# The gate's columns spread by TensorE, queries' tables made on ScalarE, and two chunks' gate products moved to VectorE and GpSimd

### What is the reference?

```python
# attention with a decaying state, per head (gamma depends on the head)
for t in range(S):
    state = gamma * state + einsum('bhd,bhe->bhde', k[:, :, t], v[:, :, t])
    y[:, :, t] = scale * einsum('bhd,bhde->bhe', q[:, :, t], state)
x = y.transpose(0, 2, 1, 3).reshape(N, D)
# routing: pairs (token, expert) in order of falling logit, an expert takes at most N // E tokens
logits = x @ w_gate
...
h = np.maximum(x[mask] @ w1[e], 0.0); out[mask] = h @ w2[e]
# dense layer
h = out @ w_in
return (softplus(h)) @ w_out
```

### What was edited?

- The gate's columns come as one load of 16 KB onto one partition. TensorE spreads each of the eight columns of 512 over the partitions by a product with a row of ones, in two PSUM banks in turn, and ScalarE copies each back into `gate_cols`. The products stand between the first scores and outputs; 46 of the 70 dummy products (`keep_busy`) go.
- Of the queries' tables only that of c = 1 is loaded. ScalarE makes each next one from the one before, by a factor per partition (`per_chunk`).
- Chunks 0 and 1 have their gate products on VectorE and GpSimd like the others; only chunk 23 keeps them on TensorE.
- ScalarE copies the turned rows of chunk 23 before it sums the products of chunk 22, not after.
- The mask comes as two loads with a semaphore each; the load of the small constants has its own semaphore, later in the queue, and VectorE makes `before` and `lane` after the third chunk's masks, not ahead of all masks.

```diff
@@ -45,7 +45,9 @@
     ktab = gamma[:, None] ** -np.arange(S, dtype=np.float64)
     ktab = ktab.reshape(H, n_chunk, P).transpose(2, 1, 0)
     n_tile = B * n_chunk
+    per_chunk = np.repeat(gamma ** P, Dh).reshape(n_pair, 2 * Dh).T
     small = {
+        "per_chunk": per_chunk,
         "ident": np.eye(P),
         "before": (i[:, None] < i[None, :]).astype(float),
         "lane": np.broadcast_to(i + 1.0, (P, P)),
...
@@ -165,13 +167,14 @@
         RING = 4
         X_RING = 3
         assert X_RING == RING - 1
-        GATE_ON_PE = (0, 1, NT - 1)
-
-        ld_mask = sem("ld_mask")
+        GATE_ON_PE = (NT - 1,)
+
+        ld_mask = [sem(f"ld_mask{i}") for i in range(2)]
+        ld_ktab = sem("ld_ktab")
         ld_const = sem("ld_const")
         ld_gate = sem("ld_gate")
-        ld_qtab = [sem(f"ld_qtab{c}") for c in range(NCH)]
+        ld_qtab = sem("ld_qtab")
         ld_qk = [sem(f"ld_qk{i}") for i in range(RING)]
         ld_kv = [sem(f"ld_kv{i}") for i in range(RING)]
         st_rows = [sem(f"st_rows{i}") for i in range(3)]
...
@@ -269,6 +277,8 @@
         row = sbuf(attn, "row", [P, 3, D])
         unused = sbuf(attn, "unused", [P, 2, D])
         product = sbuf(attn, "product", [P, 2, D])
+
+        one_row = unused[0:1, 0, 0:P]
         attn.close()
 
         masked_l = sbuf(ctx, "masked_l", [P, E, NT])
...
@@ -495,20 +505,18 @@
                     chunk_read(w, n - RING)
                 e.dma_start(chunk[:, n % RING, CH // 2:CH], qkv[n, :, CH // 2:CH]).then_inc(ld_kv[n % RING], 16)
 
-            def load_qtab(c):
-                e.dma_start(qtab[:, c], c_qtab.rearrange("p (c a b) -> p c a b", c=NCH, a=NPAIR)[:, c]).then_inc(ld_qtab[c], 16)
-
             load_qk(0)
-            e.dma_start(mask[:], c_mask.rearrange("p (a b) -> p a b", a=2)).then_inc(ld_mask, 16)
+            e.dma_start(gate_cols[0:1].rearrange("p e d -> p (e d)"), gate_c.partition_broadcast(1)).then_inc(ld_gate, 16)
+            for half in range(2):
+                e.dma_start(mask[:, half], c_mask.rearrange("p (a b) -> p a b", a=2)[:, half]).then_inc(ld_mask[half], 16)
             load_qk(1)
             load_kv(0)
-            e.dma_start(ktab[:], c_ktab.rearrange("p (a b) -> p a b", a=NCH)).then_inc(ld_const, 16)
+            e.dma_start(ktab[:], c_ktab.rearrange("p (a b) -> p a b", a=NCH)).then_inc(ld_ktab, 16)
+            e.dma_start(qtab[:, 1], c_qtab.rearrange("p (c a b) -> p c a b", c=NCH, a=NPAIR)[:, 1]).then_inc(ld_qtab, 16)
             e.dma_start(small[:], c_small).then_inc(ld_const, 16)
-            e.dma_start(gate_rows[:], gate).then_inc(ld_const, 16)
-            load_qtab(1)
             load_kv(1)
             load_qk(2)
-            load_qtab(2)
+            e.dma_start(gate_rows[:], gate).then_inc(ld_const, 16)
             load_kv(2)
             def load_raw(n, src):
                 e.dma_start(w_raw[:, n % X_RING, :], src).then_inc(ld_raw[n % X_RING], 16)
...
@@ -521,12 +529,8 @@
                 if n + RING - 1 < NT:
                     load_qk(n + RING - 1)
                     load_kv(n + RING - 1)
-                    if n + RING - 1 < NCH:
-                        load_qtab(n + RING - 1)
                 elif n < NT:
                     load_raw(n - (NT - RING + 1), w_mlp[FM - 1 - (n - (NT - RING + 1))])
-                if n == 0:
-                    e.dma_start(gate_cols[:].rearrange("p e d -> p (e d)"), gate_c.partition_broadcast(P)).then_inc(ld_gate, 16)
             for n in range(RING - 1, KEPT):
                 w.wait_ge(kept_summed, 2 * (n - X_RING + 1))
                 load_raw(n, w_mlp[FM - 1 - n])
...
@@ -579,6 +583,8 @@
                 y_bank = Y_BANKS[n % 3]
                 w.wait_ge(masked, 2 * (n + 1))
                 w.wait_ge(ld_kv[n % RING], 16 * (n // RING + 1))
+                if n < 3:
+                    w.wait_ge(gate_kept, (0, E - 1, E)[n])
                 if n >= 3:
                     w.wait_ge(row_out, n - 2)
                     logits_read(w, n - 3)
...
@@ -618,14 +624,25 @@
                     mm = e.matmul(psum[:, bank, 0:E], rowT[:, n % 2, k, :], gate_rows[:, k, :], start=k == 0, stop=k == KD - 1)
                 mm.then_inc(gate_summed, 1)
 
-            keep_busy(30, Y_BANKS[2])
+            def spread_gate(xs):
+                w.wait_ge(ld_gate, 16)
+                for x in xs:
+                    w.wait_ge(one_row_set, 1)
+                    if x >= 2:
+                        w.wait_ge(gate_kept, x - 1)
+                    e.matmul(psum[:, Y_BANKS[1 + x % 2], :], one_row, gate_cols[0:1, x, :], start=True, stop=True).then_inc(gate_spread, 1)
+
+            keep_busy(24, Y_BANKS[2])
+            spread_gate((0, 1))
             for n in range(NT + 3):
                 if n < NT:
                     scores(n)
                     if n < 2:
-                        keep_busy(20, Y_BANKS[2])
+                        spread_gate((2 + 2 * n, 3 + 2 * n))
                 if 1 <= n <= NT:
                     outputs(n - 1)
+                    if n == 1:
+                        spread_gate((E - 2, E - 1))
                 if n - 3 in GATE_ON_PE:
                     gate_product(n - 3)
                 if n - 2 in GATE_ON_PE:
...
@@ -839,10 +856,42 @@
                 w.wait_ge(kept_summed, m + 1)
                 e.copy(kept_half(m)[2], psum[:, kept_bank(m), :]).then_inc(kept_split, 1)
 
-            dots = 0
+            def next_table(c):
+
+                if c == 2:
+                    w.wait_ge(ld_qtab, 16)
+                    w.wait_ge(ld_const, 32)
+                else:
+                    w.wait_ge(qtab_made, NPAIR * (c - 2))
+                for a in range(NPAIR):
+                    e.activation(qtab[:, c, a, :], qtab[:, c - 1, a, :], ACT.Copy,
+                                 scale=per_chunk[:, a:a + 1]).then_inc(qtab_made, 1)
+
+            def keep_gate(x):
+
+                w.wait_ge(gate_spread, x + 1)
+                e.copy(gate_cols[:, x, :], psum[:, Y_BANKS[1 + x % 2], :]).then_inc(gate_kept, 1)
+
+            def keep_dots(m):
+                n_dve = E - pool_experts(m)
+                for x in range(n_dve, E):
+                    i = (x - n_dve) % 2
+                    made_dots[0] += 1
+                    w.wait_ge(products, made_dots[0])
+                    e.activation(product[:, i], product[:, i], ACT.Copy, accum_out=logits[:, x, m:m + 1]).then_inc(act_dots, 1)
+
+            made_dots = [0]
+            for x in range(E - 2):
+                keep_gate(x)
+            next_table(2)
             for n in range(NT + 3):
                 if 1 <= n <= NT:
                     keep_rows(n - 1)
+                if n == 1:
+                    keep_gate(E - 2)
+                    keep_gate(E - 1)
+                if 1 <= n <= NCH - 3:
+                    next_table(n + 2)
                 m = n - 3
                 if m in GATE_ON_PE:
                     w.wait_ge(gate_summed, gates_upto(m))
...
@@ -854,17 +903,13 @@
                         w.wait_ge(gate_summed, gates_upto(m) - 1)
                     e.copy(rowT[:, m % 2].rearrange("p k i -> p (k i)"), psum[:, Y_BANKS[m % 3], :]).then_inc(rowT_kept, 1)
                     if m == NT - 1:
-                        w.wait_ge(ld_const, 48)
+
+                        keep_dots(m - 1)
                         e.mul(minus[:], ident, -1.0).then_inc(negated, 1)
                         keep_high(0)
                         keep_high(1)
-                elif 2 <= n < NT + 2:
-                    n_dve = E - pool_experts(m)
-                    for x in range(n_dve, E):
-                        i = (x - n_dve) % 2
-                        dots += 1
-                        w.wait_ge(products, dots)
-                        e.activation(product[:, i], product[:, i], ACT.Copy, accum_out=logits[:, x, m:m + 1]).then_inc(act_dots, 1)
+                elif 0 <= m < NT - 2:
+                    keep_dots(m)
 
             def split(s, layer):
                 n = load_turn(s)
...
@@ -944,25 +989,27 @@
         def vector_program(e):
             w = Waits(e)
             e.memset(ones[:], 1.0).then_inc(ones_set, 1)
-            w.wait_ge(ld_const, 48)
-            e.tensor_copy(before[:], small[:, at["before"][0]:at["before"][1]])
-            e.tensor_copy(lane[:], small[:, at["lane"][0]:at["lane"][1]]).then_inc(tabs_set, 1)
+            e.memset(one_row, 1.0).then_inc(one_row_set, 1)
 
             dots = 0
             slot_dot = [0, 0]
             for n in range(NT + 3):
                 if n < NT:
                     w.wait_ge(scored, n + 1)
-                    w.wait_ge(ld_mask, 16)
                     if n >= 2:
                         w.wait_ge(y_ready, n - 1)
                     for half in range(2):
+                        w.wait_ge(ld_mask[half], 16)
                         e.tensor_tensor(score[:, n % 2, half, :], psum[:, S_BANK + 2 * (n % 2) + half, :], mask[:, half, :],
                                         ALU.mult).then_inc(masked, 1)
```

(20 more changed lines are left out.)

### What does the profiler show before the change?

The page is one execution under the profiler, slowest core; times in us unless marked ns, Lnnn a source line. Parts: engine busy times, 40 slices in busy tenths (PEclk is TensorE's granted clock), DMA queues, the critical chain, the costliest instruction groups (busy, mean ns, idle before and its releaser), DMA issues.

```text
span 1039.0 us, 17048 instructions
## 1 busy us (share of the span) xinstructions
PE 1009.4 (97%) x6145; PEld 903.4 (87%) x6145; DVE 732.7 (71%) x2509; ACT 517.8 (50%) x1052; POOL 158.1 (15%) x146
## 2 busy tenths in 40 slices
PE   8999888899999999999999999999999999999997
PEld 8989844888889888988898889988998899989996
DVE  2899978877787778877887788778967643454321
ACT  1466645435453546354635453545354545453543
POOL 3799902000110001000200010001100110011001
PEclk9999989999999999999999999999999999999999
DMA  9888624510241014201420143013301341033000
GB/s 355 305 283 284 215 84 146 190 38 1 82 147 57 1 65 148 73 1 62 135 89 1 62 122 102 1 62 97 129 1 61 95 153 36 1 111 113 1 1 31
DMA packets 30276, 102.31 MB, mean 98 GB/s; under 512 B 3952, under 2 KB 4080, under 8 KB 30064
## 3 DMA queue, kind: packets, MB, share of 16 engines
q1 hardware_dynamic: 26352, 88.63, 25.6%
q0 software_dynamic: 3840, 12.59, 3.6%
HBM read 88.62 MB, written 12.58 MB: 97 GB/s over the span
## 4 chain that ended last, share of the span: by engine, by line
PE 77%; DVE 11%; ACT 4%; POOL 3%; DMA 3%; issue 2%; SPq 0%; POOLq 0%; DVEq 0%
PE psum L724 23%; PE psum L726 22%; PE psum L725 22%; PE psum L586 3%; PE psum L572 2%; POOL product L1292 2%; DVE hits L1012 1%; DVE tally L1016 1%; PE psum L593 1%; PE psum L602 1%; DVE wb_lo L1207 1%; DVE wa_lo L1204 1%; PE psum L655 1%; DMA rows_io<-x_rows,tok 1%; ACT wa_hi L876 1%
## 5 line engine op out<-in xcount | busy, mean ns | idle before, releaser
L1224 DVE SCALAR_TENSOR_TENSOR soft<-psum,soft 128x384 f32<-128x384 f32 x128 | 71.2, 557 | 129.3 <-ACT soft L905 129.0
L724 PE MATMUL psum<-mT_hi,kept 128*128 128x384 f32 x416 | 145.5, 350 | 0.0
L726 PE MATMUL psum<-mT_hi,kept 128*128 128x384 f32 x416 | 140.0, 337 | 0.0
L725 PE MATMUL psum<-mT_lo,kept 128*128 128x384 f32 x416 | 139.9, 336 | 0.0
L901 ACT ACTIVATE soft<-psum 128x384 f32<-128x384 f32 x128 | 62.9, 492 | 133.2 <-PE psum L726 133.2
L726 PE MATMUL psum<-kept,a_lo 128*128 128x512 f32 x312 | 123.6, 396 | 0.0
L725 PE MATMUL psum<-kept,a_hi 128*128 128x512 f32 x312 | 123.2, 395 | 0.0
L724 PE MATMUL psum<-kept,a_hi 128*128 128x512 f32 x312 | 121.3, 389 | 0.0
L1305 POOL DMA_INDIRECT rows_io<-x_rows,tok x24 | 25.2, 1052 | 584.6 <-DVE tok L1190 579.7
L911 ACT CAST a_hi<-soft 128x384 fp32r<-128x384 f32 x128 | 65.7, 513 | 92.8 <-DVE soft L1224 92.8
L724 PE MATMUL psum<-xT_hi,wa_hi 128*128 128x384 f32 x256 | 89.3, 349 | 1.5 <-DVE xT_lo L1197 1.4
(11 more groups left out here) (159 smaller groups left out, 2273.8 us busy)
## 6 DMA issues: line engine op xcount, KB each, us to landing
w_raw<-w_expert SPq DMA_DIRECT2D x64, 512.0 KB, 3.6
chunk<-qkv SPq DMA_DIRECT2D x48, 512.0 KB, 6.1
w_raw<-w_mlp SPq DMA_DIRECT2D x37, 512.0 KB, 3.5
x_rows<-row SPq DMA_DIRECT2D x24, 256.0 KB, 3.0
gate_cols<-gate_c SPq DMA_DIRECT2D x1, 2048.0 KB, 16.5
qtab<-c_qtab SPq DMA_DIRECT2D x5, 256.0 KB, 9.6
mask<-c_mask SPq DMA_DIRECT2D x1, 512.0 KB, 5.4
rows_io<-x_rows,tok POOLq DMA_INDIRECT x24, 3.6
```

Source lines behind the costliest of these rows:

```text
L724: e.matmul(o, lh, rh, start=start, stop=False, skip_group_check=True)
L725: e.matmul(o, lh, rl, start=False, stop=False, skip_group_check=True)
L726: return e.matmul(o, ll, rh, start=False, stop=stop, skip_group_check=True)
L1224: e.scalar_tensor_tensor(out=q, in0=psum[:, work_bank(("step", s)), 0:CAP], scalar=0.0, in1=q, op0=ALU.max, op1=ALU.add).then_inc(soft_don ...
```

### How fast was the old version?

| | before |
|---|---|
| median of three runs | 1042.61 us |
| profiled execution, its own time | 1040.95 us |
| its span | 1039.0 us |
| busy in the span: TensorE, VectorE, ScalarE, GpSimd | 97%, 71%, 50%, 15% |
| busy from 0 to 10 us: TensorE, VectorE, GpSimd | 8.08, 0.17, 1.14 us |
| busy from 10 to 20 us | 8.76, 4.93, 5.54 us |
| busy from 20 to 30 us | 10.00, 2.17, 3.05 us |
| busy from 40 to 50 us | 10.00, 10.00, 8.68 us |
| busy from 50 to 60 us | 10.00, 10.00, 10.00 us |
| busy from 130 us to the end | 887.51, 628.69, 52.78 us |
| load of `gate_cols`, one of 2048 KB, issue to landing | 16.5 us |
| loads of the queries' tables, five of 256 KB, median | 9.6 us |

### What did the forecast say?

VectorE and GpSimd, gapless from 40 us, were taken to bound the attention stage through their start and tail. A late start against added products and tail gains left 1 to 3 us saved of 1042.6: 1040.8 us, range 1036.5 to 1045.

### What happened to the run time?

The edit cost 1.2% of the run time.

The kernel after took 1055.1 us (median of four runs, 1054.32 to 1055.45) against 1043.89 us for the kernel before (the three runs above and a fourth): a ratio of 1.0123 with a 95% interval of 1.0092 to 1.0154. The profiled execution took 1054.32 us, its span is 1052.5 us, 13.5 us more than before.

What follows compares the result with a forecast made beforehand.

Steps and rivals of the forecast that it cites:

- The step that failed: Start of the attention stage, TensorE: eight spreads cost 9 to 11 us, two or three slow; third chunk's scores at 18 to 20 us.
- The 0.95 us that the prediction took: TensorE's start: time at full clock of a product with 512 columns, against 2.07 us where TensorE had just idled.
- 3.6 us of free time: TensorE's start: dummy products of 3.6 us, whose place the eight spreads partly take.
- The shift of the start: VectorE and GpSimd, busy without a gap from 40 us: the stage's end follows from when that load starts and its tail.
- The moved products: Gate products moved off TensorE: 11 more on VectorE (6.8 us) and 5 more on GpSimd (6.3 us).
- The tail: End of the logits: last chunk's 1.89 us gate product overlaps GpSimd; two casts queued earlier give back about 1 us.
- the 1 to 3 us that were forecast: Attention stage as a whole: net saving of 1 to 3 us of 1042.6, no change beyond 0.5%.
- The slow side that was named: Start of the stage: gate's row lands near 9 us, four spreads run at 2 us, everything shifts by 6 us, 1048 us.

Runs made afterwards that it cites:

- the run whose third chunk waited for a load: Kernel after without spreads, 70 dummy products back, gate's columns as a 2 MB load behind the second chunk's keys and values: 1045.55 us, ratio 1.004.

### Why was the prediction wrong?

The prediction was no change beyond 0.5%, 1040.8 us with a range to 1045. Measured were 1055.1 us, 1.2% slower.

**The main cause.** The eight products that spread the gate's columns read one partition each, and around them TensorE stood at 1.2 GHz from 7.2 to 37.9 us although it was never idle in that time. Added alone to the kernel before, with nothing waiting for them, eight such products made it 1.44% slower (1.09 to 1.79%). With the same products over 128 partitions the kernel after was 0.44% slower than the kernel before (0.29 to 0.58%), not 1.23%. By these two ratios, as an estimate, about two thirds of the loss go with the low clock; in the rest, the products' own time and a later load of their row were not told apart. With the spreads taken out, the dummy products back and all else of the change kept, it was level with the kernel before (ratio 0.9988, 0.9969 to 1.0006). Why the chip grants such products the low clock, the runs do not show.

**The step that failed.** The prediction said that two or three of the eight spreads would be slow, because TensorE had just idled, that all eight would cost 9 to 11 us, and that the third chunk's scores would start at 18 to 20 us. It took the low clock for a matter of idle time before the work, over as soon as TensorE is busy. Six of the eight were slow (3.77 us for a pair against 1.98), they took 13.3 us together, and the chunks' own products between and behind them ran at half pace as well: 3.68 us for a chunk's first outputs instead of 2.00. The scores started at 27.79 us, 11.3 us later than before: 13.3 us for the spreads and 3.1 us for the slower products of the first two chunks (9.9 us against 6.8), less the 3.6 us of dummy products and 1.2 us of waiting for the mask that fell away, which makes 11.6. VectorE waited 13.55 us for them with its masks and 4.08 us for the next ones. (The 0.95 us that the prediction took for a product of 512 columns is a row of four products of 128; the size was right all the same, since the fast pair took 1.98 us.)

The Trainium skill, "TensorE: Matmul & The Clock Gate", Part 1, says that the throttled state is the default, that activity lifts it, and that the ratio follows how busy the engine has recently been, so that idle time costs clock. That last part agrees with the run whose third chunk waited for a load: behind an idle time of 6.94 us TensorE went on at half pace. Where busy means that instructions run, this case differs: from 10 to 30 us TensorE was busy 20.00 of 20 us at a clock of 0.50, and the measurement decides.

**The dummy products.** The prediction counted the removed ones as 3.6 us of free time (the 40 behind the first scores took 2.32 and 1.29 us). In the kernel before they do more than fill time: with 24 of 70 left, and no spreads, it took 0.6% more (0.39 to 0.81%), since its clock came up near 29 us. But put back beside the one-partition spreads they gained nothing (ratio 1.0131 against 1.0123). So they are not the reason for this loss, though the kernel before, which has no spreads, needs them.

**What was right.** The shift of the start does pass through to the end: from about 40 us VectorE and GpSimd are again busy without a gap, and 11.3 us at the third chunk's scores became 13.5 us at the logits (not one to one: with the spreads over 128 partitions 6.9 us became 4.8). The moved products cost what was reckoned (0.62 and 1.26 us each). The tail gained 0.8 us, estimated at 1: from GpSimd's last product to the logits 3.47 us before (128.21 to 131.68) and 2.71 us after (142.51 to 145.22). It did not come by the way that was said: the last chunk's gate product was to run while GpSimd still multiplies, but began at 142.65 us, just after GpSimd's end, and ran beside ScalarE's last two sums instead. With spreads and low clock out of the way, the rest ended the logits at 129.42 us instead of 131.68, the 1 to 3 us that were forecast, though that is one profile of each, and the timed runs are too close to tell it from nothing.

**The slow side that was named** was a late landing of the gate's row and four spreads at 2 us, for 1048 us. The row was not late: the first spread started at 5.33 us. The number of slow spreads and the pace of everything else were underrated.

**What stays open.** GpSimd waited 9.1 us with its third product, until ScalarE had summed the first, which stands behind the next chunk's rows in ScalarE's order (4.8 us in the kernel whose spreads read 128 partitions). That wait was not tested alone; VectorE, without it, ended its products about as late as GpSimd.

### What carries over to other kernels?

When a load is replaced by work on TensorE, price that work by what it leaves the clock at as well as by its columns: look at the granted clock and the pace of the neighbours, not at the busy share. A product that reads one partition to broadcast a row was the dear form at the start of this kernel (whether it is so later, in a dense stage, was not tested); with the plain 2 MB load, placed behind the loads that TensorE needs first, the kernel was level with the kernel before. Before dummy products are cut, take them out alone and see when the clock comes up.

### What did the runs show of the hardware that was not expected?

- TensorE stayed at 1.2 GHz for some 30 us while it was busy throughout (kernel after, 0.50 from 7.2 to 37.9 us). With the same products over 128 partitions the clock was at 1.00 from 14.4 us on.
- A clock that was up fell without any idle time before it. In the kernel before with all dummy products kept and one-partition products added, a pair of these took 1.98 us at 12.33 us, the clock fell at about 15.8 us, and the 20 dummy products that began at 15.34 us did not bring it back: the next pair, at 17.25 us, took 3.78 us.
- Behind the last spread the chunks' own products ran from 27.79 to 37.9 us until the clock was back; in the kernel before with 24 dummy products they ran at the pace of 1.2 GHz from 12.88 to about 29 us, without a gap (3.68 us for a chunk's first outputs, 2.00 from 29.62 us on).
